# Rearranged first pair, a smaller share of tile 0 in the attention block, and aligned TensorE operands in a fused attention, MLP and expert kernel

## The chip, the cores and the metric

The kernel runs on one core of a Trainium2 chip. The metric is the device time of one execution in microseconds (us). Three runs of the kernel before gave 1178.02, 1178.30 and 1178.84 us (median 1178.3).

## The reference

The layer is three blocks in a row, all in float32.

```python
# attention, per batch (4) and head (8): S = 576 rows, D = 64
scores = q @ k.T / sqrt(D), causal;  local = softmax(scores) @ v
q_p = where(q > 0, q, exp(q) - 1) + 1
mem_out = (q_p @ M_prev) / (q_p @ z_prev + 1e-6)
x = g * mem_out + (1 - g) * local          # g = sigmoid(beta) per head
# MLP on N = 2304 tokens, d = 512, d_ff = 1536
xn = x / sqrt(mean(x*x) + 1e-6) * rms_g
x = (silu(xn @ w_gate) * (xn @ w_val)) @ w_out
# experts: 8, top one of each token, f = 1024
out = gate * sigmoid(x @ w_output_gate)[e] * (relu(x @ w1[e]) @ w2[e])
```

## The kernel before

The program is three blocks of instructions, one after the other on each engine: attention, MLP, experts. Every matrix product of float32 values is done in three products: each operand is split into a high part (rounded to the type fp32r, named `...H`) and the remainder (`...L`), and high x high, high x low and low x high are added up in the matrix engine's accumulator.

**Attention.** The 32 heads go in 16 pairs; a pair's q and k stand in `q_raw` and `k_raw` with the two heads above each other in the 128 partitions. For each pair ScalarE scales k (`scale_k`, L430), makes the high parts (`high_q` L435, `high_k` L439), and GpSimd the low parts (`split_qk`, L269 and L271). SyncE's queue then copies the parts inside the on-chip memory into stacked operands (`stack_qk`, L196 and L197): for head a of the pair, `q_st` holds qH over qL, `kH_st` holds kH twice, `kL_st` holds kL twice. That is six copies of 64 partitions x 576 elements for a head, twelve for a pair. The same is done for the feature map phi(q) with four copies (`stack_phi`, L206 and L207). After the twelve copies of a pair the queue issues the loads of the next pair's q and k (`load_qk`, L179 and L180), so the raw tiles have one buffer each.

TensorE runs one software pipeline over 160 steps (5 row tiles of 32 heads): scores of step g (L354 to L365), turning of the probabilities of step g-2 (L375), value product of step g-4 (L389 to L398). One semaphore, `qk_stacked`, counts all twelve copies of a pair, and TensorE waits for all of them ahead of the pair's first score. DVE takes row maxima, ScalarE exponents; the first row maximum of the program stands behind the three operations on the gates (L539 to L543), and ScalarE's queue begins with the exponent of beta (L426), which waits for the small load of beta by GpSimd's queue.

The weights of the MLP's first product, `gvH` and `gvL`, are made inside the attention block. At its end the TensorE does the first two of three thirds (c = 0, 1; `gated_products`, 24 products of 512 columns each, L62 to L65) of MLP tile 0. A third is 512 of the 1536 hidden columns. Then the block ends: each engine goes on to the MLP block when all engines have come to the end.

**MLP.** 18 tiles of 128 tokens. A tile has 72 products for gate and value (L62 to L65), 36 for the output (L870 to L872), all of 512 columns, transposes of 128 columns (L859), and the router's small products (L883). Tile 0 is special: the second product's weights `woH` and `woL` are made during it (`out_high` on ScalarE, L953, and L1062 on DVE, from six pieces of `wo_raw`, of which pieces 0 and 1 are loaded in the attention block). ScalarE's order in tile 0 is: sigmoid 0, square, sigmoid 1, `out_high` 0 and 1, high part of the turned hidden third 0, ...

**Experts.** 25 slots of 128 tokens, each with 24 products of 512 columns for the first matrix (L1330 to L1332) and 24 for the second (L1345 to L1347), again all in three parts.

**Where the tensors stand.** Tensors are put in the on-chip memory in the order of their allocation, each at the next multiple of 32 bytes. By that order the moving operands `gvH` and `gvL` begin 160 bytes behind a multiple of 512 (32 behind a multiple of 128), `woH` and `woL` 32 bytes behind one, the experts' `wH` and `wL` 160 bytes, and the stationary `xH` 160, `sH` and `sL` 480, `cxH` and `hH` 160. In the attention `q_st`, `kH_st`, `kL_st` and `phi_st` begin 64 bytes behind a multiple of 256, and their sources `qH`, `qL`, `kH`, `kL` 160 behind one. All slices of these tensors that a product reads are multiples of 512 bytes further on, except those of the stacked k (multiples of 128) and of `v_hl` (multiples of 16).

## Time and profile before

| | |
|---|---|
| median of 3 runs | 1178.3 us |
| the profiled execution | 1177.61 us |
| its span, first to last instruction | 1175.5 us |
| outside the span | 2.1 us |
| TensorE matmul busy | 1084.3 us (92%) |
| TensorE weight loads busy | 913.0 us (78%) |
| DVE, ScalarE, GpSimd busy | 579.1, 444.1, 481.9 us |
| attention, 24.2 to 313.4 us | DMA engines busy 85% of it |
| MLP, 324.6 to 820 us | TensorE busy 489.9 of 495.4 us |
| experts, 860 to 1165 us | TensorE busy 301.5 of 305 us |

A product's duration in the trace (0.39 us for 512 columns) is its whole way through the array; products overlap, and the next one starts about 0.23 us after it. What bounds a row of products is therefore read from their starts, not from their durations. A copy by DMA has a duration of issue (0.6 us on the queue) and a time to landing.

### The profile page before, as it was taken

The numbers are of one execution on the slowest core, as the hardware profiler recorded it, in microseconds if no ns is written. First come the engines' busy times: TensorE is split into PE (matmuls) and PEld (weight loads), VectorE is DVE, ScalarE is ACT, GpSimd is POOL, SyncE is SP. The second block draws the span as 40 slices with busy tenths as digits, with TensorE's granted clock in tenths as the row PEclk, the third lists the DMA queues.
The fourth block names the chain that finished last, engine by engine and source line by source line (L and its number), as shares of the span: only waits on it lengthen the run. The fifth ranks groups of instructions, "written<-read, shape, count | busy, mean of one in ns | idle before, by whom it ended". The sixth has DMA issues, their size and how long they took to land. (4 is left out here: it accounts for less than half of the span.)

```text
span 1175.5 us, 19096 instructions
## 1 busy us (share of the span) xinstructions
PE 1084.3 (92%) x6132; PEld 913.0 (78%) x6132; DVE 579.1 (49%) x1240; ACT 444.1 (38%) x919; POOL 481.9 (41%) x516
## 2 busy tenths in 40 slices
PE   1999999999989999999999999999199999999996
PEld 0888888888878888888888888887178888888885
DVE  1789888889553333333333333333371428580510
ACT  2777777777342112211122111211144433444332
POOL 3678888887300000000000000000145768886752
PEclk9999999999989999999999999999589999999999
DMA  6799999998120000000000000003172535662100
GB/s 146 180 240 246 224 242 264 232 239 204 57 94 19 19 19 19 18 18 18 18 18 18 21 26 26 9 9 142 69 241 75 176 111 180 202 209 78 56 26 0
DMA packets 66956, 123.68 MB, mean 105 GB/s; under 512 B 9946, under 2 KB 21506, under 8 KB 66886
## 3 DMA queue, kind: packets, MB, share of 16 engines
q1 hardware_dynamic: 62278, 111.27, 33.6%
q0 software_dynamic: 4608, 11.51, 3.2%
q8 instruction: 40, 0.66, 0.2%
q14 instruction: 30, 0.25, 0.1%
HBM read 70.60 MB, written 16.23 MB: 74 GB/s over the span
## 5 line engine op out<-in xcount | busy, mean ns | idle before, releaser
L824 POOL DMA_INDIRECT idlist<-ids,pos x18 | 18.9, 1051 | 442.9 <-DVE pos L1058 442.9
L1003 DVE TENSOR_TENSOR gs<-scores,sig 128x512 f32<-128x512 f32 x54 | 37.4, 692 | 237.0 <-ACT sig L934 236.9
L934 ACT ACTIVATE sig<-scores 128x512 f32<-128x512 f32 x54 | 32.3, 598 | 239.8 <-PE scores L65 239.8
L396 PE MATMUL heads_out<-v_hl,pTH 128*128 128x208 f32 x480 | 121.5, 287 | 0.0
L398 PE MATMUL heads_out<-v_hl,pTL 128*128 128x208 f32 x480 | 115.5, 275 | 0.0
L1484 DVE CAST wH<-w_raw 128x1024 fp32r<-128x1024 f32 x56 | 49.3, 881 | 128.6 <-PE ph L1332 84.8
L1491 DVE TENSOR_TENSOR wL<-w_raw,wH 128x1024 fp32r<-128x1024 f32 x64 | 92.7, 1457 | 2.0 <-ACT wH L1412 2.0
L398 PEld LDWEIGHTS heads_out<-v_hl,pTL 128*128 128x128 f32 x480 | 92.3, 192 | 0.0
L396 PEld LDWEIGHTS heads_out<-v_hl,pTH 128*128 128x128 f32 x480 | 92.2, 192 | 0.0
L375 PE MATMUL turned<-ident,probs 128*128 128x128 f32 (+1 forms) x480 | 75.7, 266 | 16.5 <-DVE pTL L571 15.0
L870 PE MATMUL py<-woH,sH 128*128 128x512 f32 x216 | 87.0, 403 | 1.7 <-DVE sL L1011 1.6
L62 PE MATMUL scores<-gvH,xH 128*128 128x512 f32 x216 | 87.7, 406 | 0.0
L463 ACT ACTIVATE probs<-scores,neg_max 128x128 f32<-128x128 f32 (+3 forms) x128 | 67.3, 526 | 50.5 <-DVE neg_max L558 50.1
L872 PE MATMUL py<-woH,sL 128*128 128x512 f32 x216 | 85.0, 394 | 0.0
L63 PE MATMUL scores<-gvH,xH 128*128 128x512 f32 x216 | 84.8, 393 | 0.0
L62 PE MATMUL scores<-gvL,xH 128*128 128x512 f32 x216 | 84.8, 392 | 0.0
L871 PE MATMUL py<-woL,sH 128*128 128x512 f32 x216 | 84.8, 392 | 0.0
L63 PE MATMUL scores<-gvL,xH 128*128 128x512 f32 x216 | 84.7, 392 | 0.0
L64 PE MATMUL scores<-gvH,xL 128*128 128x512 f32 x216 | 84.6, 392 | 0.0
L65 PE MATMUL scores<-gvH,xL 128*128 128x512 f32 x216 | 84.4, 391 | 0.0
L1330 PE MATMUL ph<-wH,cxH 128*128 x200 | 81.1, 406 | 2.5 <-DVE cxL L1496 2.5
L1345 PE MATMUL pyc<-wH,hH 128*128 x200 | 80.3, 401 | 2.4 <-POOL hL L1257 2.4
(198 smaller groups left out, 2845.7 us busy)
## 6 DMA issues: line engine op xcount, KB each, us to landing
w_raw<-w SPq DMA_DIRECT2D x64, 512.0 KB, 4.2
kH_st<-kH SPq DMA_DIRECT2D x64, 144.0 KB, 2.8
kL_st<-kL SPq DMA_DIRECT2D x64, 144.0 KB, 3.0
gv_raw<-gv_chunks SPq DMA_DIRECT2D x12, 512.0 KB, 5.6
v_raw<-v_pairs SPq DMA_DIRECT2D x16, 320.0 KB, 4.0
y_mid<-yr SPq DMA_DIRECT2D x18, 264.0 KB, 2.1
q_raw<-q_pairs SPq DMA_DIRECT2D x16, 288.0 KB, 3.8
k_raw<-k_pairs SPq DMA_DIRECT2D x16, 288.0 KB, 5.1
```

What stands on the lines that cost most here:

```text
L62: pe.matmul(gate, xH[:, k, :], w[:, 0, k, cols], start=start, stop=stop)
L63: pe.matmul(value, xH[:, k, :], w[:, 1, k, cols], start=start, stop=stop)
L64: pe.matmul(gate, xL[:, k, :], gvH[:, 0, k, cols], start=False, stop=end)
L65: mm = pe.matmul(value, xL[:, k, :], gvH[:, 1, k, cols], start=False, stop=end)
L396: pe.matmul(out[:, 0:WIDE], pTH[g % 2][:, part], values, start=False, stop=False, skip_group_check=True)
L398: last = pe.matmul(out[:, 0:WIDE], pTL[g % 2][:, part], values, start=False, stop=(j == i), skip_group_check=True)
L870: pe.matmul(py[:, :], sH[:, k, :], woH[:, k, :], start=(k == 0), stop=False)
L871: pe.matmul(py[:, :], sH[:, k, :], woL[:, k, :], start=False, stop=False)
L872: mm = pe.matmul(py[:, :], sL[:, k, :], woH[:, k, :], start=False, stop=(k == NC * KF - 1))
L1330: pe.matmul(ph[c][:, :], xH[:, k, :], weight(wH, par, k, c), start=begin, stop=False)
L1345: pe.matmul(py[:, :], hH[:, k, :], weight(wH, par, i, c), start=begin, stop=False)
L1491: dve.tensor_tensor(wL[:, e % 2, i, :], w_raw[:, i, :], wH[:, e % 2, i, :].bitcast(F32), ALU.subtract).then_inc(w_ready, 1)
```

## The change

Four things are done.

1. **First pair.** q and k have separate loads and semaphores. Of the first pair, DVE makes the low parts instead of GpSimd; the six copies of head 0 are issued first, each as soon as its source is there, and its two copies of kL from ScalarE's queue; head 1's copies come behind them, with the loads of pair 1 between. ScalarE's exponent of beta and DVE's gate values come behind the first pair's phi. `qk_stacked` becomes two semaphores, one for each head of a pair, for all pairs, so that TensorE waits for six copies ahead of each head.
2. **Tile 0.** TensorE does one third of MLP tile 0 at the end of the attention block, the second third is now the first work of the MLP block. The wait for the stored attention output moves from ScalarE's first high part to DVE's second hidden third, with `hid` and `yT` allocated last.
3. **MLP and experts.** `operand` puts a gap ahead of a tensor so that it begins at a multiple of 512 bytes: `gvH`, `gvL`, `woH`, `woL`, `sH`, `sL`, `xH`, `xL`, the experts' `wH`, `wL`, `cxH`, `cxL`, `hH`, `hL`, and `ident`.
4. **Attention.** All operands of TensorE begin at multiples of 256 bytes, `v_hl` and `mz_hl` too (their slices keep their steps), and the sources of the copies too; small tensors are put into the gaps.

No product, and no element-wise operation, is added or taken away.

```diff
+        def operand(name, shape, dt=F32R, line=LINE):        # LINE = 512
+            gap = -(-(-nc.sbuf_base // 32) * 32) % line
+            if gap:
+                sb(f"{name}_gap", [P, gap], U8)
+            return sb(name, shape, dt)
...
-        q_st = [[sb(f"q_st{p}{a}", [P, W], F32R) for a in range(2)] for p in range(2)]
+        q_st = [[operand(f"q_st{p}{a}", [P, W], line=256) for a in range(2)] for p in range(2)]
...
+            def stack_first():
+                sp.wait_ge(qk_high, 1)
+                stack_rows(0, q_st, qH, None)
+                sp.wait_ge(qk_high, 2)
+                stack_rows(0, kH_st, kH, kH)
+                sp.wait_ge(split_chain, 1)
+                stack_rows(0, q_st, None, qL)
+                sp.wait_ge(qk_split, 1)
+                load_k(1)
+                stack_rows(1, q_st, qH, qL)
+                load_q(1)
+                stack_rows(1, kH_st, kH, kH)
+                stack_rows(1, kL_st, kL, kL)
...
             def split_qk(n):
+                if n == 0:
+                    pool.wait_ge(qk_split, 1)
+                    return
...
-                if a == 0 and i == 0:
-                    pe.wait_ge(qk_stacked, 16 * QK_STACKS * (n + 1))
+                if i == 0:
+                    pe.wait_ge(qk_stacked[a], 16 * QK_STACKS * (n + 1))
...
-            for c in range(2):
-                gated_products(pe, sh, c, c).then_inc(sh["gv_done"], 1)
+            gated_products(pe, sh, 0, 0).then_inc(sh["gv_done"], 1)
...
             def high_q(n):
+                act.wait_ge(q_loaded, 16 * (n + 1))
                 if n > 0:
-                    act.wait_ge(qk_stacked, 16 * QK_STACKS * n)
+                    for a in range(2):
+                        act.wait_ge(qk_stacked[a], 16 * QK_STACKS * n)
...
+            def stack_low_k():
+                act.wait_ge(qk_split, 1)
+                for rows in (slice(0, D), slice(D, P)):
+                    act.dma_start(kL_st[0][0][rows, 0:S].bitcast(F32), kL[0:D, :].bitcast(F32)
+                                  ).then_inc(qk_stacked[0], 16)
...
+            def split_first():
+                dve.wait_ge(qk_high, 1)
+                dve.tensor_tensor(qL[:, :], q_raw[:, :], qH[:, :].bitcast(F32), ALU.subtract).then_inc(split_chain, 1)
+                dve.wait_ge(qk_high, 2)
+                dve.tensor_tensor(kL[:, :], k_raw[:, :], kH[:, :].bitcast(F32), ALU.subtract).then_inc(qk_split, 1)
...
-        woH = sb("woH", [P, NC * KF, DM], F32R)
-        woL = sb("woL", [P, NC * KF, DM], F32R)
+        woH = operand("woH", [P, NC * KF, DM])
+        woL = operand("woL", [P, NC * KF, DM])
+        sH = operand("sH", [P, NC * KF, P])
+        sL = operand("sL", [P, NC * KF, P])
...
+                products(t, 1, par)
                 if prev:
-                    products(t, 1, par)
                     turn_y(t - 1, 1 - par)
...
-        wL = sb("wL", [P, 2, PIECES, 1024], F32R)
+        wL = operand("wL", [P, 2, PIECES, 1024])
```

On SyncE's queue the beginning of the program before reads as follows. `q_st00` is the stacked q of buffer 0, head 0.

```order
L179 DMA q_raw<-q_pairs 128x576
L180 DMA k_raw<-k_pairs 128x576
L185 DMA v_raw<-v_pairs 128x640
L186 DMA mz_raw<-mz_pairs 128x130
L196 DMA q_st00<-qH 64x576 [waits qk_split,pads_ready]
L197 DMA q_st00<-qL 64x576
L196 DMA kH_st00<-kH 64x576
L197 DMA kH_st00<-kH 64x576
L196 DMA kL_st00<-kL 64x576
L197 DMA kL_st00<-kL 64x576
L196 DMA q_st01<-qH 64x576
L197 DMA q_st01<-qL 64x576
```

The same queue in the changed program, behind the same four loads:

```order
L208 DMA q_st00<-qH 64x576 [waits qk_high]
L208 DMA kH_st00<-kH 64x576 [waits qk_high]
L208 DMA kH_st00<-kH 64x576
L208 DMA q_st00<-qL 64x576 [waits split_chain]
L196 DMA k_raw<-k_pairs 128x576 [waits qk_split]
L208 DMA q_st01<-qH 64x576
L208 DMA q_st01<-qL 64x576
L191 DMA q_raw<-q_pairs 128x576 [waits phi_ready,qk_split]
L208 DMA kH_st01<-kH 64x576 x2
L208 DMA kL_st01<-kL 64x576 x2
L244 DMA phi_st00<-phiH 64x576 [waits phi_split]
```

The queue no longer waits for the last split before its first copy, and the loads of pair 1 stand among head 1's copies. ScalarE's queue in the changed program, from its start (buffer numbers left out):

```order
L483 ACTIVATE qH<-q_raw 128x576 [waits q_loaded]
L476 ACTIVATE k_raw<-k_raw 128x576 [waits k_loaded]
L487 ACTIVATE kH<-k_raw 128x576 [waits k_scaled]
L498 ACTIVATE phi_e<-q_raw 128x576
L533 DMA kL_st<-kL 64x576 [waits qk_split]
L533 DMA kL_st<-kL 64x576
L502 ACTIVATE phi_e<-phi_e 128x576 [waits phi_min]
L493 ACTIVATE phiH<-phi_e 128x576 [waits phi_ready]
L472 ACTIVATE gtmp<-gtmp 128x32 [waits beta_loaded]
L511 ACTIVATE probs<-scores,neg_max 128x128 [waits max_done,pads_ready]
L476 ACTIVATE k_raw<-k_raw 128x576 [waits k_loaded]
L483 ACTIVATE qH<-q_raw 128x576 [waits qk_stacked1,qk_stacked0,q_loaded]
```

Before, the operation on `gtmp` stood first and there were no copies on this queue. On TensorE, where the attention block of the changed program ends and the MLP block begins (UNCONDITIONAL_BRANCH is the border):

```order
L66 MATMUL scores<-gvH,xL 128x512
L67 MATMUL scores<-gvH,xL 128x512
L86 UNCONDITIONAL_BRANCH
L913 UNCONDITIONAL_BRANCH
L64 MATMUL scores<-gvH,xH 128x512
L65 MATMUL scores<-gvH,xH 128x512
```

The border now stands behind 24 products of tile 0 and not behind 48; the other 24 follow it, ahead of the first turning of a hidden third.

## Rows read from the trace of the kernel before

**Rows 1.** Windows: width, then PE, PEld, DVE, ACT, POOL busy (count); clock, DMA share, GB/s.
```profile
24.20:313.40 289.20, 266.24 (x2148) 236.11 (x2149) 246.18 (x589) 207.33 (x425) 215.99 (x212) 1.00 0.85 220
324.60:820.00 495.40, 489.91 (x2407) 405.26 (x2408) 182.06 (x455) 100.71 (x183) 31.05 (x57) 0.99 0.08 28
860.00:1165.00 305.00, 301.53 (x1474) 251.06 (x1473) 128.98 (x119) 119.64 (x288) 211.26 (x210) 1.00 0.39 125
```
**Rows 2.** Timeline of TensorE, starts in us, products of tile 0, full clock.
```profile
319.42 0.39 PE L62 MATMUL scores<-gvL,xH 128*128 128x512 f32 x1
...
324.18 0.39 PE L65 MATMUL scores<-gvH,xL 128*128 128x512 f32 x1
```
**Rows 3.** Timeline, the same products at half clock, and windows around them.
```profile
329.71 0.63 PE L63 MATMUL scores<-gvH,xH 128*128 128x512 f32 x1
...
332.27 0.63 PE L63 MATMUL scores<-gvH,xH 128*128 128x512 f32 x1
...
328.40:331.00 2.60, 2.60 (x9) 2.22 (x10) 2.57 (x4) 1.81 (x3) 0.00 (x0) 0.50 0.00 0
```
**Rows 4.** Timeline of TensorE, the output product of tile 0.
```profile
338.52 0.39 PE L870 MATMUL py<-woH,sH 128*128 128x512 f32 x1
...
343.10 0.39 PE L872 MATMUL py<-woH,sL 128*128 128x512 f32 x1
```
**Rows 5.** The page's groups of products: count, busy us, mean ns.
```profile
L62 PE MATMUL scores<-gvH,xH 128*128 128x512 f32 x216 | 87.7, 406 | 0.0
L1330 PE MATMUL ph<-wH,cxH 128*128 x200 | 81.1, 406 | 2.5 <-DVE cxL L1496 2.5
```
**Rows 6.** Issues before 12 us: KB, us to landing.
```profile
q_raw<-q_pairs SPq DMA_DIRECT2D x1, 288.0 KB, 3.0
mz_raw<-mz_pairs SPq DMA_DIRECT2D x1, 65.0 KB, 8.0
```
**Rows 7.** Timeline of the first pair.
```profile
0.81 0.40 SPq L179 DMA_DIRECT2D q_raw<-q_pairs  x1
13.83 1.25 POOL L278 CAST v_hl<-v_raw 128x640 fp32r<-128x640 f32 x1
17.30 1.40 POOL L291 TENSOR_TENSOR phiL<-phi_e,phiH 128x576 fp32r<-128x576 f32 x1
20.97 0.60 SPq L197 DMA_DIRECT2D kL_st<-kL  x1
24.29 0.45 PE L354 MATMUL scores<-kH_st,q_st 128*128 128x128 f32 x1 [24.29 <-DMA kL_st<-kL]
28.02 0.67 ACT L435 ACTIVATE qH<-q_raw 128x576 fp32r<-128x576 f32 x1
31.25 0.46 PE L389 MATMUL heads_out<-mz_hl,phi_st 128*128 128x130 f32 x1
31.56 0.47 SPq L196 DMA_DIRECT2D q_st<-qH  x1
32.28 0.78 DVE L548 SCALAR_TENSOR_TENSOR phi_e<-q_raw,phi_e 128x576 f32<-128x576 f32 x1
```
**Rows 8.** Issues, 12 to 32 us, to landing.
```profile
kL_st<-kL SPq DMA_DIRECT2D x4, 144.0 KB, 3.1
phi_st<-phiL SPq DMA_DIRECT2D x2, 144.0 KB, 4.8
```
**Rows 9.** Timeline of one turn of the loop over pairs.
```profile
44.75 0.69 ACT L430 ACTIVATE k_raw<-k_raw 128x576 f32<-128x576 f32 x1 [0.74 <-DMA k_raw<-k_pairs]
62.24 0.69 ACT L430 ACTIVATE k_raw<-k_raw 128x576 f32<-128x576 f32 x1 [0.69 <-DMA k_raw<-k_pairs]
```
**Rows 10.** Waits of TensorE, 26 to 325 us: total us, times, longest.
```profile
PE scores L354 <- DMA kL_st<-kL: 5.2, 8, 1.1
```
**Rows 11.** Timeline and issues at the border of the blocks.
```profile
328.40 1.09 PE L859 MATMUL turn<-ident,hid 128*128 128x128 f32 x4 [3.83 <-DVE hid L1005]
...
wr<-w_router SPq DMA_DIRECT2D x1, 32.0 KB, 1.9
```

More of the change, by code:

```diff
@@ L8 @@
 I32 = mybir.dt.int32
+U8 = mybir.dt.uint8
 ALU = mybir.AluOpType
@@ L23 @@
 INF = float("inf")
+LINE = 512
 def when(engine, sem, count):
@@ L116, in attention_program @@
         coef = [sb(f"coef{i}", [P, NT, 2]) for i in range(2)]
+        mz_hl.append(operand("mz_hl1", [P, 2, 2, DV], line=256))
+        gates = sb("gates", [P, B * H, 2])
+        mz_raw = sb("mz_raw", [P, 2, DV])
+        probs = [operand(f"probs{i}", [P, W], F32, line=256) for i in range(4)]
+        pTH, pTL = ([operand(f"{n}{i}", [P, FULL * P], line=256) for i in range(2)] for n in ("pTH", "pTL"))
+        o_sb = [sb(f"o_sb{i}", [P, NT, 2 * DV]) for i in range(2)]
         att_part = sb("att_part", [P, NT, D])
@@ L141, in attention_program @@
         phi_split = sem("phi_split")
-        qk_stacked = sem("qk_stacked")
+        qk_stacked = [sem(f"qk_stacked{a}") for a in range(2)]
         phi_stacked = sem("phi_stacked")
@@ L186, in load_v, with stack_rows @@
                 sp.dma_start(mz_raw[:, :, :], mz_pairs[n]).then_inc(v_loaded, 16)
+            def stack_rows(a, dst, first, second):
+                to, head = dst[0][a], slice(a * D, (a + 1) * D)
+                for rows, src in ((slice(0, D), first), (slice(D, P), second)):
+                    if src is not None:
+                        sp.dma_start(to[rows, 0:S].bitcast(F32), src[head, :].bitcast(F32)).then_inc(qk_stacked[a], 16)
+            def stack_first():
[11 more added lines that the diff above has]
+                stack_rows(1, kL_st, kL, kL)
             def stack_qk(n):
@@ L645, in sb, with operand @@
             return ctx.enter_context(nc.sbuf_tensor(name, shape, dt))
+        def operand(name, shape, dt=F32R, line=LINE):
+            gap = -(-(-nc.sbuf_base // 32) * 32) % line
+            if gap:
+                sb(f"{name}_gap", [P, gap], U8)
+            return sb(name, shape, dt)
         def pb(name, shape, dt=F32):
@@ L1123, in sb, with operand @@
             return ctx.enter_context(nc.sbuf_tensor(name, shape, dt))
+        def operand(name, shape, dt=F32R, line=LINE):
+            gap = -(-(-nc.sbuf_base // 32) * 32) % line
+            if gap:
+                sb(f"{name}_gap", [P, gap], U8)
+            return sb(name, shape, dt)
         def pb(name, shape, dt=F32):
```

124 lines of the change are left out of this document (73 added, 51 removed).

## The prediction, made before the changed kernel was run

> **What bounds the kernel now.** I read four views, in this order. First the windows of the three blocks [rows 1]: in the MLP TensorE is busy 489.9 of 495.4 us and in the experts 301.5 of 305, so nearly two thirds of the time is a row of products and nothing else; in the attention TensorE waits for 23 us of 289 and the DMA engines are busy 85%. Second the timeline of TensorE, for what one product costs. Third the beginning, where TensorE has no work until 24.29 us [rows 7]. Fourth the waits [rows 10] and the timeline of one pair [rows 9], for what paces the attention.
>
> A product of 512 columns costs its distance to the next start. From 319.42 to 324.18 us there are 21 steps: 4.76 / 21 = 0.2267 us [rows 2]. At 2.4 GHz 512 columns are 0.2133 us, so each step has 13.3 ns on top. At the lower level, 1.2 GHz, 512 columns are 0.4267 us, and there six steps take 2.56 us, 0.4267 each [rows 3]: nothing on top. So the 13.3 ns are no fixed cost of issuing a product; they appear only where the array asks for its columns twice as fast. I read them as the memory side that feeds the moving operand. In the output product of tile 0 twenty steps take 4.58 us, 0.229 each [rows 4], though it has the same columns: its operands stand at other offsets from a multiple of 128 bytes (32 moving, 96 stationary) than those of the gate and value products (32 and 32).
>
> **Part 1, the first pair.** q lands at 0.81 + 3.0 = 3.8 us and k about a microsecond later [rows 6, 7]. ScalarE no longer stands behind beta, so qH ends at 4.5 and kH at 6.1 (three operations of 0.67, each start 0.6 behind the last). DVE splits kL in about 0.75 us; the nearest row is its 0.78 us operation of the same size [rows 7], 1.5 if GpSimd reads at the same time. So kL is there at 6.9 us. Of head 0's six copies SyncE issues four, at 0.6 us and a little each [rows 7], from 4.5 on and ScalarE two from 6.9 on; the last issue is near 7.5 and lands 3 us later [rows 8]. First score: 10.4 us, against 24.29. That is 13.9 us earlier.
>
> Not all of it stays. ScalarE's high_q of pair 1 must wait until head 1's copies have landed: SyncE has the loads of pair 1 and six more copies to issue, until 13.1 us, landing 15.7. Before, that operation was at 28.02 [rows 7]: 12.3 us earlier. From there the old distance of 3.54 us to the first copy of pair 1 (31.56 [rows 7]) stays. The first value product needs phi: GpSimd can begin the split of v when the last load lands, 2.2 + 8.0 = 10.2 us [rows 6], and needs 18.7 - 13.83 = 4.9 us to the end of phiL [rows 7]; four copies of 0.62 and a landing of 4.8 [rows 8] give 21.5 us, against 31.25. That is 9.7 us earlier, and a new wait of some 2.5 us. After it the pairs are paced by a loop that TensorE isn't in: k landed, scaled, split, stacked, next k loaded; one turn is 62.24 - 44.75 = 17.5 us [rows 9], and ScalarE waits for the load at its beginning. This loop starts 12.3 us earlier. TensorE, 9.7 us early, catches up, as its eight waits for the last kL copy, 5.2 us [rows 10], go: it needs only head 0's copies at a pair's start. I take 11.5 us; ends 9 and 14.
>
> **Part 2, the border.** Before, TensorE idled 3.83 us and then ran at half clock [rows 3, 11]. Now the 24 products behind the border start when the router's weights have landed, 0.3 + 1.9 us behind it [rows 11]: 1.6 us less idle. If the clock stays up, the products that ran at 0.4267 save 0.2 us each, 10 to 12 of them, 2.2 us. Against it: ScalarE makes woH only after sigmoid 1, which now waits for those 24 products (5.4 us), so `woL` may come late for the second third of the output product, by up to 3 us. I take 3 us gained; ends 6 gained and 3 lost.
>
> **Parts 3 and 4, the aligned operands.** No row shows an aligned moving operand at full clock, so the price is bounded. One end: nothing changes, 0. The other: the 13.3 ns go altogether. The page's groups give the count, of which one of each kind stands in [rows 5]: six groups of 216 for gate and value, three for the output, six of 200 in the experts, 1944 + 1200 = 3144 products. 3144 x 13.3 ns = 41.9 us. The output product's extra 2.3 ns x 648 = 1.5 us go too if their cause is the offset. My value: a read of 2048 bytes that starts off a boundary needs one piece more, and 13.3 ns is just what 32 columns (128 bytes) take at full clock, a seventeenth piece on sixteen. Aligned, that piece is gone. I leave 2.5 ns of the 13.3 for issuing and take 10.8 ns: 34.0 + 1.5 = 35.5 us. That 35.5 us stand at the end is clear from rows 1, as little else ends a wait there; GpSimd, the next busiest engine in the experts, is at 211 of 305 us.
>
> The Trainium skill (TensorE: Matmul & The Clock Gate, "Wait — 56ns, not 53.3ns?") states a warm distance of N / 2.4 GHz + 2.5 ns, which is 215.8 ns for 512 columns, and N / 1.2 GHz cold. The cold rule agrees with the 0.4267 of the trace; the warm one doesn't agree with its 0.2267, and by that rule there are 10.9 ns a product to be had, 34 us over 3144.
>
> In the attention the ten long score products of a head gain the same 10.8 ns at most, 320 x 10.8 = 3.5 us, if TensorE sets the pace; for the short value products (208 columns) I count nothing. The copies inside the memory may land sooner with both ends aligned; the loop holds twelve of them and a load. I take 4 us for both; ends 0 and 9.
>
> **Sum.** 11.5 + 3 + 35.5 + 4 = 54 us off the profiled execution's 1177.6, which is 1123.6; the median of the runs is 0.7 above the profiled execution, so 1124.3. As several TensorE steps in the loop bodies have small extras that aligning may not touch, I name 1126.
>
> **Rivals.**
>
> *The offset has no part in the 13.3 ns.* They belong to swapping a float32 stationary operand for each product. For it: every product loads its own stationary operand, and weight loads are 78% busy. Against it: at half clock there is nothing on top. Then parts 3 and 4 give 0 to 3 us, and 11.5 + 3 + 1 leave 1177.6 - 15.5 + 0.7 = 1163. The Trainium skill (SBUF — State Buffer, "Specifications (TRN2)") puts the memory's lines at 16 bytes; every tensor here starts at a multiple of 32, so by that rule the gaps change nothing and this rival holds.
>
> *Half of it.* The pieces are 64 bytes: one piece too many is 6.7 ns, 21 us, and the time 1142.
>
> *The other side: aligned operands meet.* The moving and the stationary operand now both start at multiples of 512, and the two reads of TensorE run side by side; rows 4 show that the pair of offsets matters (0.229 against 0.2267). If equal offsets cost a product x more than now, parts 1 and 2 and a microsecond in the attention (15.5 us) are used up at x = 4.9 ns; at 9.3 ns, a step of 0.236, it is +29 us and 1192. Against it: in the gate and value products both offsets are 160 already, and they have the shorter step.
>
> **How the numbers follow.** My forecast, alignment takes most of the surplus: 0.55, own range 1115 to 1138. No effect: 0.33, 1157 to 1168. Half: 0.07. Slower by meeting operands: 0.05. The time is the likeliest's, 1126. The range 1117 to 1166 takes in the first three with their ends. A measurement of this kernel tells about 0.2%, 2.4 us, from no change. Faster by more than that: 0.55 + 0.33 + 0.07 and a little off for a border or first pair that goes wrong, 0.94; same 0.01; slower 0.05.
>
> **What would show it.** In the profile after: the first score near 10.4 us, and a wait at the first value product until about 21.5; the start of scaling k (now L476) still 17.5 us apart, or 17 if the copies land sooner; between the blocks an idle of 2.2 us and no stretch at 0.50 clock; a step of 0.216 in the gate and value products, and the same in the output product. A step of still 0.2267 makes the forecast wrong by 35 us and the first rival right; 0.220 is the second.

## The result and the profile after

The changed kernel took 1167.1 us (median of four runs, 1165.3 to 1168.7), the kernel before 1178.2 beside it: ratio 0.9906, 95% interval 0.9889 to 0.9923. That is 11 us less, not 52, and outside the range of 1117 to 1166. The profiled execution has a span of 1166.0 us, against 1175.5.

| stage in the trace (us) | before | after | difference |
|---|---|---|---|
| start to first score | 24.3 | 15.4 | -8.9 |
| first score to first gate product of tile 0 | 289.2 | 287.1 | -2.1 |
| from there to the last output product of tile 0 | 38.3 | 41.3 | +3.0 |
| from there to the last output product of tile 17 | 470.6 | 469.1 | -1.5 |
| to the end | 353.1 | 353.0 | -0.1 |

The windows of the three blocks, in the columns of [rows 1]:

```profile
15.40:302.50 287.10, 264.99 (x2148) 236.11 (x2149) 247.45 (x589) 206.07 (x425) 215.89 (x213) 1.00 0.82 222
313.80:812.90 499.10, 493.76 (x2434) 409.25 (x2433) 180.63 (x453) 98.07 (x179) 30.01 (x49) 1.00 0.09 29
850.00:1155.00 305.00, 301.53 (x1474) 250.92 (x1473) 129.47 (x119) 119.62 (x288) 205.43 (x210) 1.00 0.38 125
```

MLP and experts are what they were: the same 1474 products of the experts take the same 301.53 us. The timeline of TensorE says why: gate and value products of tile 1, and the end of tile 0's output product:

```profile
344.05 0.39 PE L64 MATMUL scores<-gvH,xH 128*128 128x512 f32 x1
...
348.81 0.39 PE L65 MATMUL scores<-gvL,xH 128*128 128x512 f32 x1
...
341.33 0.39 PE L943 MATMUL py<-woH,sH 128*128 128x512 f32 x1
...
343.82 0.39 PE L945 MATMUL py<-woH,sL 128*128 128x512 f32 x1
```

From 344.05 to 348.81 there are 21 steps, 0.2267 us each, exactly those of [rows 2], though both operands now stand on multiples of 512. The output product has eleven steps in 2.49 us, 0.2264, where it had 0.229 [rows 4]. So of parts 3 and 4 the small term alone shows in the products: 2.3 ns x 648 = 1.5 us, the fourth line of the table.

The first pair, timeline (and three rows of the DMA view of the first 8 us: KB each, us to landing; queue, packets, MB, share of the 16 engines):

```profile
3.64 0.68 ACT L483 ACTIVATE qH<-q_raw 128x576 fp32r<-128x576 f32 x1 [1.54 <-DMA q_raw<-q_pairs]
5.81 0.76 DVE L609 TENSOR_TENSOR kL<-k_raw,kH 128x576 fp32r<-128x576 f32 x1 [0.70 <-ACT kH L487]
6.60 1.24 ACTq L533 DMA_DIRECT2D kL_st<-kL  x2
15.42 0.45 PE L399 MATMUL scores<-kH_st,q_st 128*128 128x128 f32 x1 [15.42 <-DMA kL_st<-kL]
20.89 0.68 ACT L483 ACTIVATE qH<-q_raw 128x576 fp32r<-128x576 f32 x1 [3.23 <-DMA kL_st<-kL]
24.14 0.46 PE L434 MATMUL heads_out<-mz_hl,phi_st 128*128 128x130 f32 x1
...
kL_st<-kL ACTq DMA_DIRECT2D x2, 144.0 KB, 6.9
gtmp<-beta POOLq DMA_DIRECT2D x1, 16.0 KB, 8.3
q0 software_dynamic: 22, 0.02, 34.5%
```

The issues came when the forecast had them (the last of head 0's near 7.2 us). The landings didn't: 6.9 us on the median instead of the 3.1 of [rows 8]. The last row names a suspect: 22 packets of the software queue (the queue of the loads that GpSimd issues), 0.02 MB in all, hold a third of the time of the 16 DMA engines in those 8 us. They are the load of the gates' eight numbers, four times over for each of 128 partitions. The trace of the kernel before has the same load with the same share, so it could have been seen there:

```profile
gtmp<-beta POOLq DMA_DIRECT2D x1, 16.0 KB, 8.2
q0 software_dynamic: 21, 0.02, 34.3%
```

The border, timelines of TensorE, ScalarE and DVE, and one window:

```profile
310.45 0.54 PE L64 MATMUL scores<-gvH,xH 128*128 128x512 f32 x1 [2.23 <-DMA wr<-w_router]
310.78 0.63 PE L65 MATMUL scores<-gvH,xH 128*128 128x512 f32 x1
...
330.97 0.63 PE L943 MATMUL py<-woH,sH 128*128 128x512 f32 x1 [3.62 <-DVE sL L1084]
...
317.84 0.60 ACT L1007 ACTIVATE sig<-scores 128x512 f32<-128x512 f32 x1 [6.84 <-PE scores L67]
318.34 2.00 ACT L1023 ACTIVATE woH<-wo_raw 128x1024 fp32r<-128x1024 f32 x2
...
327.77 1.23 DVE L1135 TENSOR_TENSOR woL<-wo_raw,woH 128x1024 fp32r<-128x1024 f32 x1 [0.91 <-ACT woH L1023]
...
310.40:313.40 3.00, 2.95 (x8) 2.36 (x9) 1.38 (x2) 0.60 (x2) 0.76 (x2) 0.55 0.00 0
330.80:333.60 2.80, 2.63 (x7) 2.04 (x8) 1.94 (x3) 1.25 (x2) 0.00 (x0) 0.57 0.98 323
```

The wait of 3.83 us [rows 11] became one of 2.23, as forecast, but a second one of 3.62 us came at 330.97, and behind each of the two the granted clock was 0.55 and 0.57. ScalarE made `woH` 0 and 1 only at 318.34, behind a sigmoid that had waited 6.84 us for the second third. SyncE can load the next pieces of `wo_raw` only when both engines are through with these. So the second of DVE's next two `woL` began only at 327.77, and behind it stood the hidden third and `sL` that TensorE needed.

In the waits of TensorE from 26 to 325 us the row of [rows 10] is gone; the wait for the turned probabilities' low part grew from 15.0 to 17.9 us:

```profile
PE turned L420 <- DVE pTL L636: 17.9, 54, 1.3
```

### The profile page after: what moved, and what is told of

It is laid out like the page before. It is cut to its first block and busy times, and to the rows that moved or that the text cites. A ratio compares the mean times of both kernels' runs of the same rounds, so it can differ in the third digit from the quotient of the medians.

```text
span 1166.0 us, 19128 instructions
## 1 busy us (share of the span) xinstructions
PE 1082.7 (93%) x6132; PEld 913.3 (78%) x6132; DVE 581.3 (50%) x1242; ACT 442.9 (38%) x919; POOL 472.6 (41%) x514
## 5 line engine op out<-in xcount | busy, mean ns | idle before, releaser
L420 PE MATMUL turned<-ident,probs 128*128 128x128 f32 (+1 forms) x480 | 75.8, 266 | 21.0 <-DVE pTL L636 17.9
L636 DVE TENSOR_TENSOR pTL<-turned,pTH 128x128 fp32r<-128x128 f32 (+4 forms) x160 | 76.4, 477 | 15.2 <-ACT pTH L524 14.9
## 6 DMA issues: line engine op xcount, KB each, us to landing
kH_st<-kH SPq DMA_DIRECT2D x64, 144.0 KB, 2.7
kL_st<-kL SPq DMA_DIRECT2D x62, 144.0 KB, 2.9
```

Of the source, the lines that this page charges most:

```text
L636: dve.tensor_tensor(pTL[g % 2][:, 0:w], turned[g % 2][:, 0:w], pTH[g % 2][:, 0:w].bitcast(F32), ALU.subtract).then_inc(low_done, 1)
```

## The experiments

Each ratio is to runs of the kernel before on the same chip in the same session. The medians of before were 1178.2 (twice), 1180.6, 1178.8 and 1180.0 us in five sessions, so ratios are compared rather than medians.

| run | median us | ratio (95%) | first score | loop | border |
|---|---|---|---|---|---|
| before | 1178.2 | | 24.3 | 280.9 | 38.3 |
| after | 1167.1 | 0.9906 (0.9889-0.9923) | 15.4 | 277.1 | 41.3 |
| no_align | 1172.4 | 0.9944 (0.9930-0.9957) | 14.0 | 283.2 | 41.6 |
| first_pair_only | 1172.9 | 0.9941 (0.9920-0.9962) | 15.4 | 282.5 | 38.5 |
| two_thirds | 1165.8 | 0.9909 (0.9885-0.9933) | 14.6 | 275.7 | 38.5 |
| copies_off | 1172.6 | 0.9949 (0.9933-0.9965) | 14.7 | 282.5 | 39.4 |
| sources_off | 1174.2 | 0.9942 (0.9922-0.9963) | 14.2 | 285.7 | 41.4 |
| dests_off | 1168.8 | 0.9914 (0.9893-0.9934) | 14.4 | 278.0 | 40.9 |
| values_off | 1167.1 | 0.9888 (0.9867-0.9909) | 14.4 | 278.8 | 39.4 |
| v_late | 1166.5 | 0.9905 (0.9890-0.9920) | 12.5 | 279.3 | 38.9 |
| beta_small | 1164.5 | 0.9862 (0.9825-0.9899) | 11.2 | 279.6 | 41.2 |
| beta_small_v_late | 1164.4 | 0.9859 (0.9822-0.9897) | 11.2 | 279.0 | 41.7 |
| wo_early | 1162.6 | 0.9837 (0.9797-0.9878) | 15.5 | 280.5 | 35.8 |
| wo_early_no_idle | 1158.7 | 0.9820 (0.9783-0.9858) | 14.0 | 275.8 | 32.2 |
| two_thirds_early_no_idle | 1164.0 | 0.9876 (0.9858-0.9894) | 14.6 | 275.2 | 37.1 |
| best | 1155.6 | 0.9800 (0.9783-0.9816) | 11.8 | 279.3 | 32.2 |

The last three columns are read from the timeline of each run's profile: start of the first score; first to last value product on the memory and normaliser (a head's beginning, L434); first gate product of tile 0 to its last output product. Between aligned kernels the loop goes from 275.2 to 280.5 us without a reason in the edits, so a difference of 5 us between two profiles' loops shows nothing by itself. `bench` is left out of the table, as its block makes the whole longer.

### What a product costs (bench)

A block of bare products with nothing else running was put between MLP and experts. Each form has 24 products, each with its own weight load (code shortened: the bf16 form has tensors of its own):

```python
for name, m, s, rows, cols, width in forms:     # m, s: offset in floats of the two operands
    for i in range(24):
        pe.matmul(outs[i % 2][0:cols, 0:width], sta[0:rows, s:s + cols], mov[0:rows, m:m + width],
                  start=True, stop=True)
```

> The changed kernel with a block of bare TensorE products put between the MLP and the experts, after 72 warm-up products: groups of 24 independent products (new stationary operand load for each, two accumulator banks in turn) that differ in one thing each. Read from the distance between starts. In order: (1) both operands at a multiple of 512 bytes; (2) moving operand 32 bytes on; (3) 64; (4) 128; (5) stationary 32 on; (6) moving 32, stationary 96 on, as in the output product before; (7) both 32 on; (8) stationary of 64 columns; (9) of 32 columns; (10) 64 rows; (11) 384 moving columns; (12) 256; (13) both operands bf16; (14) like (1) again. Theory A (the 13.3 ns over 512 columns belong to a product that loads a float32 stationary operand, whatever its address): 0.2267 in (1) to (5) and (7), 0.173 in (11), 0.120 in (12), about 0.216 in (13), and less than 0.2267 in (8) and (9), as a shorter load takes less. Theory B (the moving read of float32 has a fixed start-up of 13.3 ns): 0.2267 in (8) and (9) too, 0.216 in (13). Theory C (the address matters after all): (1) is under 0.2267 here or (2) to (7) are over it; (6) at 0.229 would be the old output product's extra.

Timeline of TensorE; each row is the last product before a form and the form's first, so that neighbouring rows are 24 steps apart:

```profile
848.53 0.62 PE L1653 MATMUL bench<-bench_mov,bench_sta 128*128 128x512 f32 x2
853.97 0.63 PE L1653 MATMUL bench<-bench_mov,bench_sta 128*128 128x512 f32 x2
859.57 0.63 PE L1653 MATMUL bench<-bench_mov,bench_sta 128*128 128x512 f32 x2
865.07 0.62 PE L1653 MATMUL bench<-bench_mov,bench_sta 128*128 128x512 f32 x2
870.65 0.63 PE L1653 MATMUL bench<-bench_mov,bench_sta 128*128 128x512 f32 x2
876.25 0.63 PE L1653 MATMUL bench<-bench_mov,bench_sta 128*128 128x512 f32 x2
881.85 0.62 PE L1653 MATMUL bench<-bench_mov,bench_sta 128*128 128x512 f32 x2
887.31 0.62 PE L1653 MATMUL bench<-bench_mov,bench_sta 128*128 128x512 f32 x2
...
905.04 0.51 PE L1653 MATMUL bench<-bench_mov,bench_sta 128*128 128x384 f32 x2
907.81 0.51 PE L1653 MATMUL bench<-bench_mov,bench_sta 128*128 128x384 f32 x2
...
911.54 0.39 PE L1650 MATMUL bench<-bench_mov_bf,bench_sta_bf 128*128 128x512 bf16 x1
916.30 0.59 PE L1650 MATMUL bench<-bench_mov_bf,bench_sta_bf 128*128 128x512 bf16 x2
```

By 24 steps a form: both operands aligned, 5.44 us, 226.7 ns a product; moving operand 32 bytes on, 5.60, 233; 64 bytes, 5.50, 229; 128 bytes, 5.58, 232; stationary 32 bytes on, 5.60, 233; moving 32 and stationary 96 bytes on, 5.60, 233; both 32 bytes on, 5.46, 227. Then 384 columns: 16 steps in 2.77 us, 173.1 ns, which is 160 ns of columns at 2.4 GHz and again 13 on top; at 256 columns the median step is 120, 13.3 over 106.7. Stationary operands of 64 and 32 columns took 230 and 232 ns, no less; with 64 rows the median step is 227. In bf16 22 steps took 4.76 us, 216.4 ns, 3 on top.

So the 13.3 ns of float32 products at full clock don't grow with the columns and are there with both operands aligned: a cost per product that a seventeenth piece can't make. Of the offsets tried, equal ones (0 and 0, 32 and 32) cost nothing more and all unequal ones did. In the kernel before they were equal in gate, value and expert products already. In its output product they were 32 and 480 bytes behind a multiple of 512. The form with 32 and 96 agrees with that modulo 128 only, and the step that 128 bytes cost by themselves shows that this is not the same pair.

The Trainium skill (TensorE: Matmul & The Clock Gate, "Wait — 56ns, not 53.3ns?") states a warm distance of N / 2.4 GHz + 2.5 ns, from which 215.8 ns are estimated for 512 columns. The bf16 row agrees with 216.4 and the float32 rows with 226.7 don't, so that distance was no measure of what these products had to gain.

What makes the surplus of float32 products is open: a narrower weight load didn't shrink it, and products that share one weight load were not tried.

### Alignment, the whole and its parts

`no_align`: the changed kernel, all gaps back to 32 bytes.

```diff
-LINE = 512
+LINE = 32
-        ident_bf = operand("ident_bf", [P, P], BF16, line=256)
+        ident_bf = operand("ident_bf", [P, P], BF16, line=32)
...
```

> The changed kernel with all gaps taken out (every tensor at the next multiple of 32 bytes again), the order of work unchanged. The forecast's theory (alignment takes 10.8 ns off each of 3144 products): 1202, 35 us over the changed kernel. Theory of the trace after: no step of the gate, value and expert products moves; the output product goes back to 0.229 where its operands stand 32 and 96 bytes off, at other offsets it need not: 0 to 1.5 us in the MLP, and 0 to 2 us in the attention, where the copies landed some 0.1 to 0.2 us sooner in the changed kernel. 1167 to 1170.

Measured 0.9944 against 0.9906: alignment is worth 0.4%, 4.5 us by the ratios, and the trace has it in one place. From the end of tile 0 to the last tile the kernels need 469.1 and 469.4 us, as without the gaps the offsets of `sH` and `woH` are both 32 through the new order of allocation. The output product's gain is therefore kept in this run. The attention's loop is 6 us longer. Two rows of each trace, first ScalarE's scaling of k in pairs 2 to 15 (min/median/max ns, first and last start), second the hardware queue's packets and share from 40 to 290 us. After:

```profile
L476 ACT ACTIVATE k_raw<-k_raw x14: 677/685/689, 38.3 to 264.1; 128x576 f32<-128x576 f32 x14
q1 hardware_dynamic: 36125, 57.08, 84.1%
```

Without alignment:

```profile
L476 ACT ACTIVATE k_raw<-k_raw x14: 677/685/688, 38.1 to 269.9; 128x576 f32<-128x576 f32 x14
q1 hardware_dynamic: 36110, 57.07, 88.6%
```

Thirteen turns take 225.8 us, 17.37 each, against 231.8, 17.83. The same bytes in nearly as many packets hold the DMA engines 88.6% of the time, not 84.1%. By the packets of the trace, those of 2304 bytes (one row of a copy, or of a load of q or k) took 138.6 ns on the mean instead of 147.8 (147.7 before).

Two profiles alone would not carry this. But in the twelve traces in which the split tiles (`qH` to `phiL`) begin at multiples of 256 a turn takes 17.26 to 17.61 us, and in the five in which they don't, before among them, 17.68 to 17.95.

Two runs set the copies against TensorE's reads. `copies_off` shifts the split tiles by 32 bytes (`xH` and `xL`, which lie over them, stay on a multiple of 256) and the stacked ones to 32 short of a multiple. The first shift moves `q_raw`, `k_raw` and `phi_e` too, which are allocated with the split tiles, the second one `v_raw` and `ident_bf`:

```diff
+        sb("st_shift", [P, 64], U8)
-        q_st = [[operand(f"q_st{p}{a}", [P, W], line=256) for a in range(2)] for p in range(2)]
+        q_st = [[operand(f"q_st{p}{a}", [P, W], line=32) for a in range(2)] for p in range(2)]
...
+            early.enter_context(nc.sbuf_tensor("early_shift", [P, 32], U8))
...
-                sh[name] = nc.alloc_sbuf_tensor_at(name, shape, kind, offset=at[where])
+                sh[name] = nc.alloc_sbuf_tensor_at(name, shape, kind, offset=at[where] + 224)
```

`values_off` shifts `v_hl` and `mz_hl` alone:

```diff
+        sb("v_hl0_shift", [P, 32], U8)
-        v_hl.append(operand("v_hl0", [P, NT, 2, 2, DV], line=256))
+        v_hl.append(operand("v_hl0", [P, NT, 2, 2, DV], line=32))
...
```

> The changed kernel with the copies between the split operands of q, k and phi and their stacked form misaligned at both ends (source tiles 32 bytes past, stacked tiles 32 bytes short of a multiple of 256); the values, turned probabilities and all MLP and expert operands stay aligned, and the products of scores still read both operands at equal offsets. The run with no alignment at all took 5 us longer than the changed kernel, all of it in the attention. Theory A (these 5 us come from the copies: packets of 2304 bytes take 148 ns instead of 139, so that a pair's copies and loads take 17.8 us instead of 17.4): packets near 148 ns, period of a pair 17.7 to 17.8, ratio 0.994 to 0.995, 1171.5 to 1172.5. Theory B (they come from TensorE's reads of the value operands): packets slower, period within 0.15 of the changed kernel's 17.4, ratio 0.990 to 0.991, 1167.

> The counterpart: copies aligned as in the changed kernel, but the value operands (v_hl, mz_hl) 32 or 64 bytes past a multiple of 256 while the turned probabilities and the stacked phi that they are multiplied with stay on one, so that these products read their two operands at unequal offsets, as in the kernel before. Theory A (copies give the 5 us): packets 139 ns, ratio as the changed kernel's, 0.990 to 0.991. Theory B (TensorE's reads): the bare products at unequal offsets took 3 to 7 ns more each at 512 columns; 640 value products at 208 columns or 130 would be 1 to 4 us if every one were on the path, ratio 0.992 to 0.994.

`copies_off` gave 0.9949, as much as taking all alignment away; `values_off` 0.9888, nothing lost. So the 5 us come with the tiles of the copies and not with the value operands. ScalarE's own reading of the shifted `k_raw` is not it either: its row above has a median of 685 ns in both kernels. Then each end by itself: `sources_off` has of the first of these edits only the shift of the split tiles, `dests_off` only that of the stacked ones (with a pad of 96 bytes, which leaves them 32 short of a multiple as well).

> As the run with the copies misaligned at both ends (ratio 0.9949), but only their sources, the split tiles of q, k and phi, are 32 bytes past a multiple of 256; the stacked tiles stay on one. If the read side alone makes the packets of 2304 bytes slow: 148 ns, ratio 0.9945 to 0.9955. If only the written side does: 139 ns, ratio 0.989 to 0.991. If each adds its half: 143 ns, ratio 0.992 to 0.993.

> The counterpart: sources on a multiple of 256, stacked tiles 32 bytes short of one. If the written side alone makes the packets slow: 148 ns, ratio 0.9945 to 0.9955; if the read side alone does: 139 ns, ratio 0.989 to 0.991; by halves: 143 ns, ratio 0.992 to 0.993.

Sources off: 0.9942, destinations off: 0.9914, on the same chip 1174.2 against 1168.8 us. ScalarE's row with the sources off, then with the destinations off:

```profile
L476 ACT ACTIVATE k_raw<-k_raw x14: 682/685/688, 38.6 to 271.9; 128x576 f32<-128x576 f32 x14
```

```profile
L477 ACT ACTIVATE k_raw<-k_raw x14: 677/684/687, 37.4 to 264.0; 128x576 f32<-128x576 f32 x14
```

A turn is 17.95 and 17.43 us, so the cost comes with the shift of the tiles that the copies read. That it is the reading itself is argued, not shown: `q_raw` and `k_raw` moved with them, and the loads from HBM write into these. In the traces the 13 loads of k between 40 and 290 us landed after 5.12 us on the mean with the sources off, 4.41 with the destinations off and 4.53 in the changed kernel, the copies of kL after 3.09, 2.99 and 2.97. No run shifts the raw tiles alone. The packets' mean follows only roughly: 144.0 ns with the sources off, 140.9 with the destinations off, 142.3 with both, where 148 was expected. The 148 are of kernels whose split tiles begin 160 bytes behind a multiple of 256, and these three runs have 32 or 0; no run tells whether that is the reason. The order of whole times stands; how a packet's time adds up to a turn's isn't settled by these runs.

### The first pair

`first_pair_only` is the changed kernel without its gaps and with two thirds of tile 0 in the attention's block. It is not quite the kernel before with part 1 alone: the new order of allocation stays, and with it the equal offsets of the output product, and so does the moved wait for the stored attention output.

> The kernel before with the rearranged first pair alone: no alignment anywhere, and two thirds of tile 0 in the attention's block. The forecast gave this part 11.5 us (ends 9 and 14); the traces gave its first score 8.9 us earlier and its first value product 7.1 us earlier. If all of that lasts to the end: 1169.5 to 1171, ratio 0.993 to 0.994. If the loop over the pairs takes part of it back, since it is bound by the copies' period and not by TensorE: 1172 to 1175, ratio 0.995 to 0.997.

0.9941, 7.0 us gained (interval 4.5 to 9.4), which by the ratio is the edge of the first case. But 1.2 us of it are the output product's: from the end of tile 0 to the last tile the trace needs 469.4 us, not 470.6. What is left, 5.8 us, is the second case, in which the loop takes some back. The trace says the same: first score 8.9 us earlier, first value product 6.3, the last one 4.7. So part 1 is worth 5 to 6 of its 11.5 us. `two_thirds`, further down, differs from this run by the gaps alone; its ratio of 0.9909 gives alignment 3.8 us, beside the 4.5 above.

What held the first pair up, three runs on the landings tell. Their edits are the loads of v behind head 0's copies (`v_late`):

```diff
             load_q(0)
             load_k(0)
-            load_v(0)
...
                 sp.wait_ge(qk_split, 1)
+                load_v(0)
                 load_k(1)
```

and the gate load of 32 bytes per partition (`beta_small`), with both together in `beta_small_v_late`:

```diff
-            pool.dma_start(gtmp[:, :], bass.AP(beta.tensor, 0, [[0, P], [0, B], [1, H]])
+            pool.dma_start(gtmp[:, 0:H], bass.AP(beta.tensor, 0, [[0, P], [1, H]])
-                act.activation(gtmp2[:, :], gtmp[:, :], ACT.Exp, scale=-1.0).then_inc(gate_exp, 1)
+                act.activation(gtmp2[:, :].rearrange("p (b h) -> p b h", b=B),
+                               gtmp[:, 0:H].rearrange("p (o h) -> p o h", o=1).to_broadcast([P, B, H]),
+                               ACT.Exp, scale=-1.0).then_inc(gate_exp, 1)
```

> The changed kernel with the loads of v and of the memory matrix of pair 0 issued behind head 0's copies (after kL is split) and not ahead of them. Theory A (head 0's copies landed at 9.2 to 15.3 us, 5 to 8 us after their issue, because v's 320 KB and the small rows of mz stood ahead of them on the DMA engines): the copies land in about 3 us, first score near 10.5 instead of 15.4; the first value product then waits for phi, as v's split starts later. Theory B (the load of beta, 16 packets of 1 KB with 2.7 us each on 16 engines, holds them up): the first score moves by under 1.5 us. The whole time: A 1164 to 1168, as the loop over pairs starts from head 1's copies and from pair 1's loads, which stay behind; B 1167.

> The changed kernel with one edit: the gate parameters are loaded as 32 bytes per partition instead of 1024 (the same 8 values repeated for four batches), and the repetition is done in the exponent that reads them. In the changed kernel that load's 16 packets of 1024 bytes run at about 2.75 us each beside the first loads and copies. Theory A (this load is what makes the first copies land after 5 to 8 us instead of the 3 that the kernel before showed): last kL copy of head 0 lands near 12.5 instead of 15.3, first score at 12.7 instead of 15.4, high_q of pair 1 2 to 3 us earlier, whole kernel 2 to 3 us less, 1164.5. Theory B (the copies share the 16 DMA engines with v_raw and mz_raw, 8 us of traffic issued ahead of them, as the run with these two loads moved suggests): landings within 0.7 us, first score 14.7 to 15.4, whole kernel within 1 us of 1167.

> The changed kernel with both edits on the first pair: the small gate load, and v_raw and mz_raw of pair 0 issued behind head 0's copies (that edit by itself gave a first score at 12.5 us). If the two causes add (theory A), first score at 10.0 to 11.0, which is what the forecast had (10.4). Theory B: the gate load has no part, first score 12.0 to 12.5, within 0.5 us of the run with the late loads alone. In either case the whole kernel falls by no more than what high_q of pair 1 gains, since v now comes later: 1164 to 1166.5.

First scores at 12.5, 11.2 and 11.2 us; the first of them lies between its two theories. With the small gate load, the rows that answer to those of after:

```profile
11.15 0.45 PE L399 MATMUL scores<-kH_st,q_st 128*128 128x128 f32 x1 [11.15 <-DMA kL_st<-kL]
...
kL_st<-kL ACTq DMA_DIRECT2D x2, 144.0 KB, 3.4
gtmp<-beta POOLq DMA_DIRECT2D x1, 4.0 KB, 4.6
q0 software_dynamic: 32, 0.00, 2.2%
```

The software queue's share falls from 34.5% to 2.2% and the copies land after 3.4 us instead of 6.9. So a load of 16 KB held up copies of 144 KB. Moving the loads of v as well adds nothing (11.2 again): they matter only while the engines are short. The expectation that both would add up missed; so did the size, since the small load alone gave 4.3 us at the first score where 2.7 were expected. At the end little is left of it: 0.9862 against 0.9906 is 5 us by ratios, 2.6 by medians; the intervals leave 0 to 10, and the trace, with a loop 2.5 us longer, 0.7.

### The border

`two_thirds` undoes part 2:

```diff
-            gated_products(pe, sh, 0, 0).then_inc(sh["gv_done"], 1)
+            for c in range(2):
+                gated_products(pe, sh, c, c).then_inc(sh["gv_done"], 1)
...
-                products(t, 1, par)
                 if prev:
+                    products(t, 1, par)
```

> The changed kernel with part 2 undone: two thirds of tile 0 in the attention block again. Theory of the trace after: the new wait of 3.6 us for sL and woL in the output product, and the half clock behind it, come from ScalarE's order (woH behind sigmoid 1, which waits for the second third); from the first gate product to the end of tile 0's output product it took 38.3 us before and 41.3 after, so the time falls by 3 us, to 1164. Forecast's theory (the change at the border gains 3 us): 1170. Rival: the three microseconds come from the router weights' wait and the clock at the border, not from the order on ScalarE; then it falls too, but the wait for sL at the second third of the output product stays.

The whole time did not tell it from the changed kernel (0.9909 and 0.9906, each to 2 us and more). The stage does: 38.3, 38.5 and 38.5 us in the three kernels with two thirds (before, `two_thirds`, `first_pair_only`), 38.9 to 41.7 in the nine with one third and the old place of the weight copies, 40.6 on the mean. Part 2 cost about 2 us.

The spread among the nine has a cause that the edits don't set. All nine wait 2.2 to 2.4 us for the router's weights. In six of them the granted clock fell behind that wait, and their stage takes 40.9 to 41.7 us. In `copies_off`, `values_off` and `v_late` it stayed up, and theirs takes 38.9 to 39.4. TensorE in `v_late`, timeline and window:

```profile
310.47 0.47 PE L64 MATMUL scores<-gvH,xH 128*128 128x512 f32 x1 [2.23 <-DMA wr<-w_router]
...
310.50:313.50 3.00, 3.00 (x13) 2.48 (x14) 1.38 (x2) 0.52 (x2) 0.75 (x2) 1.00 0.00 0
```

Then its two waits were taken one after the other: `wo_early` is the first of the following edits, `wo_early_no_idle` both, `two_thirds_early_no_idle` both with the diff above.

```diff
-                sigmoid(t, 1, par)
                 if is_tile(t, 0):
                     out_high(0)
                     out_high(1)
+                sigmoid(t, 1, par)
...
-                hidden(t, 1, par)
                 if is_tile(t, 0):
                     out_low(0)
                     out_low(1)
+                hidden(t, 1, par)
```

```diff
-            pe.wait_ge(gp, 7)
-            pe.wait_ge(wr_loaded, 16)
...
             def logits(t):
+                if is_tile(t, 0):
+                    pe.wait_ge(gp, 7)
+                    pe.wait_ge(wr_loaded, 16)
```

> The changed kernel with the copies of the first two pieces of the output weights (ScalarE's high part, VectorE's low part) put ahead of the second sigmoid and of the second gated hidden on their engines in tile 0, instead of behind them. Theory A (the new 3.6 us wait of TensorE at 331 us, and the half clock that follows, come from the high copies standing behind a sigmoid that waits for the gate products of the second third): the wait shrinks to under 1 us, no half clock at 331 to 334, the time from tile 0's first gate product to the end of its output product falls from 41.3 to 37.5 to 38.5 us, whole kernel 1164. Theory B (the wait is for the last pieces of the raw output weights, which landed at 324.5 and 326.7, and their low parts): the wait stays over 2.5 us, 41 us stay, 1167.

> As the run before it, and TensorE's wait for the router's weights and for the zeros, 2.2 us between the first third and the second of tile 0, moved to its first use, the router's logits. Theory A (that idle time, with the fall to half clock behind it at 310 to 314, is a cost of its own): another 2.2 us of idle and about 1.5 us of half clock go, first gate product to end of output product 34 to 35.5 us, whole kernel 1160 to 1161. Theory B (what is gained there is waited for later at the output product, which stands at its weights and their copies): 37.5 to 38.5 us as in the run before it, 1164.

> As the run with the early weight copies and the moved wait, but with two thirds of tile 0's gate and value products in the attention's block, as before the change. Theory A (with the weights' copies and the wait out of the way, one third is the better border, since the turned hidden tile of the first third is waited for 3.8 us when two thirds stand ahead of it and nothing after): first gate product to end of the output product 35.5 to 36.5 us instead of 32.2, whole kernel 3 to 4 us over 1158.7, 1162. Theory B (the border's split never mattered, the waits were all the weights'): 32 to 33 us, 1159.

With the copies ahead of the sigmoid the stage fell from 41.3 to 35.8 us, more than the 3 to 4 expected, and the wait for `sL` is gone. With the moved wait it fell to 32.2, 6 us under the kernel before. ScalarE's timeline with `wo_early` (first gate product at 306.34, so `woH` begins 8.4 us behind it, not 15.8), then TensorE's in `wo_early_no_idle` at the border:

```profile
314.69 1.99 ACT L1023 ACTIVATE woH<-wo_raw 128x1024 fp32r<-128x1024 f32 x2
```

```profile
305.55 0.47 PE L64 MATMUL scores<-gvH,xH 128*128 128x512 f32 x1 [0.32 <-PEq L86]
```

Idle 2.23 us became 0.32, and no stretch of tile 0 ran at half clock. With two thirds and all else equal it is 37.1 us and 0.9876 instead of 0.9820, since there the turned hidden third is waited for as before:

```profile
314.36 1.12 PE L930 MATMUL turn<-ident,hid 128*128 128x128 f32 x4 [3.75 <-DVE hid L1079]
```

So with the copies and the wait in their new places part 2's border is worth 5 us in this stage; in the old ones it was a loss.

### The edits together

`best` is the changed kernel with `beta_small`, `wo_early` and the moved wait.

> The changed kernel with the three edits that gained by themselves: the gate parameters' load of 32 bytes per partition, the first pieces of the output weights copied ahead of the second sigmoid and hidden, and TensorE's wait for the router's weights at the router's logits. If they add (2.6 and 8.4 us below the changed kernel's 1167.1), 1156; if the attention takes back the earlier start, as its loop did in the run with the small load (279.6 instead of 277.1 us from the first value product to the last), 1158.7, the same as without the small load.

1155.6 us, ratio 0.9800: 23.6 us below the kernel before and about 12 below the changed one, twice the change's own gain. The first score is at 11.8 (11.2 with the small load alone), and the border takes 32.2 us as without it. Against `wo_early_no_idle` (0.9820) the small load's share is within the intervals.

## Why the prediction was wrong

**Parts 3 and 4, the failed step.** It is the sentence "a read of 2048 bytes that starts off a boundary needs one piece more, and 13.3 ns is just what 32 columns (128 bytes) take at full clock, a seventeenth piece on sixteen", with its 10.8 ns x 3144 = 34.0 us. Measured: 0.0 ns on a step of 226.7. That is 34 of the 41 us between 1126 and 1167.1. The two observations behind it were right (13.3 ns at full clock, nothing at half), the conclusion that they "appear only where the array asks for its columns twice as fast", and so grow with the columns, wasn't: at 384 and 256 columns the surplus is 13.3 still. The first rival had it, with the argument of float32 weight loads; the bench supports the constant and the float32 (3 ns in bf16), while a narrower weight load took nothing off. It was given 0.33 and named 1163; 1167.1 came. Its own range went to 1168, so the stated range, which ends at 1166, did not take in this rival with its ends as the text says.

The rival drew on the Trainium skill (SBUF — State Buffer, "Specifications (TRN2)": lines of 16 bytes) and concluded that gaps between multiples of 32 change nothing. That agrees with the gate, value and expert products, whose step did not move. It doesn't with two operands at unequal offsets, all multiples of 32, where the bench has 3 to 7 ns.

**The output product**: 1.5 us forecast, 1.5 measured. In the kernel it was 2.3 ns a product, the price of operands 32 and 480 bytes behind a multiple of 512. The bare products nearest to that (32 and 96) cost 6.6, so the size carries over only by the kernel's own rows. The gaps weren't needed for it: `no_align` keeps it with both operands at 32.

**Attention, 4 us**: 3.8 and 4.5 came by the two pairs of ratios, inside the ends 0 and 9, and with the tiles of the copies. For the 3.5 us counted as the upper end for score products no run shows anything; `q_st` and `kH_st` began at equal offsets before, too.

**Part 1, 11.5 us**: 5 to 6 measured, below the lower end of 9. The issues of head 0 stood where the sum had them; the term that failed is "the last issue is near 7.5 and lands 3 us later". The 3.1 us of [rows 8] were read at 21 us, when the early loads were over; [rows 6], with 8.0 us for `mz_raw` issued at 2.2, showed what a transfer costs in the first ten microseconds, and the copies had been moved into just these. First score 15.4 for 10.4, high_q of pair 1 at 20.9 for 15.7; the first value product at 24.1 for 21.5, without the wait of 2.5 us, since the scores and the turned probabilities before it were as late. With the small gate load the first score came at 11.2, yet the end gained 0.7 us in the trace (the runs leave 0 to 10), so the loop seems to keep less of an early start than the sum gave it. Its turn was read as 17.5 us from a single one; over thirteen it was 17.7 before and 17.4 after. The eight waits of [rows 10] went.

**Part 2, -3 us**: about +2. The idle time was right to the tenth (2.2 us). "If the clock stays up" didn't hold here: the shorter idle time was followed by a clock of 0.55 all the same, though in three of nine kernels with the same wait it stayed up. And TensorE waited 3.6 us behind the late `woL`, the danger that the text names with "up to 3 us" and charged with less than one (1.6 and 2.2 gained, 3 taken). With part 1 at -5.8, the output product at -1.5, the other alignment at -4.5 and part 2 at +2 the sum is -10, against -11 measured.

## What to carry to other kernels

Before a constant of a row of products is put down to addresses, time the product at two lengths and two offsets: a surplus that stays the same at half the columns is no matter of how many are read, and of the offsets tried here equal ones cost nothing. A landing time is a property of the moment, so a copy moved to another place takes the time of its new neighbours, and a broadcast load of small elements can be the worst of these. When work is moved across a border, follow each engine's order behind it: here two conversions behind a sigmoid and one early wait decided between +2 and -6 us.

## What the runs showed of the hardware

- From one float32 product, with its own weight load, to the next it takes 13.3 ns more than its columns' time at 2.4 GHz, for 512, 384 and 256 columns alike; in bf16 3 ns more (512 columns); at 1.2 GHz nothing (0.4267 us at 512 columns).
- Moving and stationary operand at offsets that differ by 32 to 128 bytes cost a bare float32 product 3 to 7 ns (229.3 to 233.4 for 226.7); both off by the same 32 bytes cost 0.5 ns.
- A loop of copies inside the on-chip memory with rows of 2304 bytes was slower when their sources, and the raw tiles loaded beside them, began 32 bytes off a multiple of 256: 17.95 us a turn against 17.37; with the destinations off alone, 17.43.
- A software-queue load of 16 KB, a broadcast of eight numbers, held a third of the DMA engines' time for 8 us, and copies beside it landed after 6.9 us, against 3.4 where the load was 4 KB.
- After idle times of 2.2 and 3.6 us TensorE's granted clock was 0.55 and 0.57 over some 3 us in the changed kernel; after the same 2.2 us it was 1.00 in `v_late`, `copies_off` and `values_off`.
